# From the third block of 256 tokens, the last projection runs as Strassen's seven products of 2x2 blocks of g and w_out

**Trace summary.** One profiled execution on the slowest core, in us unless ns is written; L12 is line 12 of the kernel. 1 busy time (PEld: TensorE's weight loads), 2 busy tenths in 40 slices (PEclk: granted clock), 3 DMA queues, 4 the chain that ended last, 5 costly groups with the idle time before them and its releaser, 6 DMA issues.

```text
span 419.4 us, 9756 instructions
## 1 busy us (share of the span) xinstructions
PE 410.2 (98%) x3472; PEld 333.6 (80%) x3472; DVE 243.5 (58%) x716; ACT 213.8 (51%) x610; POOL 48.4 (12%) x97
## 2 busy tenths in 40 slices
PE   8799999999999999999999999999999999999996
PEld 7688888888888876537688888888888888888885
DVE  4568888778778786305686444444444444353532
ACT  4878878777677731004585343433434343434341
POOL 2333133233213310200000000000000000000000
PEclk9999999999999999999999999999999999999999
DMA  9968989899699798999701000010101000010101
GB/s 176 256 187 247 260 248 236 250 235 274 178 234 263 243 335 314 390 386 396 290 2 51 0 31 21 0 50 0 50 0 50 0 21 29 0 50 0 50 0 52
DMA packets 76164, 61.37 MB, mean 146 GB/s; under 512 B 57952, under 2 KB 57952, under 8 KB 76128
## 3 DMA queue, kind: packets, MB, share of 16 engines
q1 hardware_dynamic: 74032, 60.37, 48.1%
q10 hardware_dynamic: 2096, 0.52, 0.7%
HBM read 56.16 MB, written 4.72 MB: 145 GB/s over the span
## 4 chain that ended last, share of the span: by engine, by line
PE 93%; ACT 4%; issue 1%; DVE 1%; POOL 0%; POOLq 0%
PE probs_turned L1277 23%; PE out_turned L1277 22%; PE scores L997 7%; PE probs_turned L1006 5%; PE scores L1263 4%; PE out_turned L1022 4%; PE routes L1050 4%; PE out_turned L1026 3%; PE scores L1172 3%; PE scores L1197 3%; ACT probs L526 3%; PE turns L1037 2%; PE turns L959 2%; PE probs_turned L1317 1%; PE routes L976 1%
## 5 line engine op out<-in xcount | busy, mean ns | idle before, releaser
L898 DVE SCALAR_TENSOR_TENSOR g<-u,scores 128x512 f32<-128x512 f32 x71 | 48.9, 688 | 97.4 <-ACT u L590 97.4
L595 ACT ACTIVATE g_hi<-g 128x512 fp32r<-128x512 f32 x71 | 44.9, 632 | 110.0 <-PE out_turned L1277 109.9
L526 ACT ACTIVATE probs<-probs,rowmin 128x128 f32<-128x128 f32 (+1 forms) x160 | 61.9, 392 | 1.3 <-DVE rowmin L682 1.3
L1277 PE MATMUL probs_turned<-w_out_hi,g_hi 128*128 128x512 f32 x136 | 53.8, 396 | 0.0
L1277 PE MATMUL probs_turned<-w_out_lo,g_hi 128*128 128x512 f32 x136 | 53.0, 395 | 0.0
L1277 PE MATMUL probs_turned<-w_out_hi,g_lo 128*128 128x512 f32 x136 | 53.0, 389 | 0.0
L1277 PE MATMUL out_turned<-w_out_hi,g_hi 128*128 128x512 f32 x136 | 52.9, 389 | 0.0
L1277 PE MATMUL out_turned<-w_out_hi,g_lo 128*128 128x512 f32 x136 | 52.9, 389 | 0.0
L1277 PE MATMUL out_turned<-w_out_lo,g_hi 128*128 128x512 f32 x136 | 52.3, 389 | 0.0
L904 DVE TENSOR_TENSOR g_lo<-g,g_hi 128x512 fp32r<-128x512 f32 x71 | 48.6, 685 | 1.8 <-ACT g_hi L595 1.8
L590 ACT ACTIVATE u<-scores 128x512 f32<-128x512 f32 x71 | 41.4, 583 | 0.6 <-PE scores L1263 0.6
(11 more groups left out here) (189 smaller groups left out, 645.7 us busy)
## 6 DMA issues: line engine op xcount, KB each, us to landing
weight_ring<-in_moe_w_dram SPq DMA_DIRECT2D x30, 1024.0 KB, 7.9
out_dram<-y SPq DMA_DIRECT2D x18, 256.0 KB, 2.0
weight_ring<-in_moe_w_out_dram SPq DMA_DIRECT2D x8, 512.0 KB, 12.9
q_in<-in_q_dram SPq DMA_DIRECT2D x15, 256.0 KB, 4.7
k_in<-in_k_dram SPq DMA_DIRECT2D x14, 256.0 KB, 4.6
v_in<-in_v_dram SPq DMA_DIRECT2D x11, 256.0 KB, 5.0
weight_extra<-in_moe_w_dram SPq DMA_DIRECT2D x2, 1024.0 KB, 7.5
weight_ring<-in_moe_w_in_dram SPq DMA_DIRECT2D x8, 256.0 KB, 10.4
```

The lines of the kernel that those rows point to most:

```text
L526: act.activation(probs[0:R, m % 2, h, :], probs[0:R, m % 2, h, :], ACT.Exp, bias=rowmin[0:R, m % 2, h:h + 1], scale=-1.0, accum_out=rsum[0 ...
L595: act.activation(g_hi[:, p % 2, :], g_sb[:, p % 4, :], ACT.Copy).then_inc(ghi_ready, 1)
L898: dve.scalar_tensor_tensor(out=g_sb[:, p % 4, :], in0=u_sb[:, p % 2, :], scalar=6.0, in1=bank[p % 4], op0=ALU.min, op1=ALU.mult).then_inc( ...
L1277: return pe.matmul(bank[4 + kk][:, :], g[:, p % 2, i * CHUNK + kk * P:i * CHUNK + (kk + 1) * P], w[:, c, :], start=(p == 0 and i == 0 and ...
```

**Timings so far.**

- time, median of 3 runs (lowest to highest): 421.79 us (421.2 to 422.23)
- span of the profiled execution, its granted TensorE clock: 419.4 us, 0.999
- TensorE busy over the span: 98%
- VectorE, ScalarE, GpSimd busy over the span: 58%, 51%, 12%
- from 355 to 380 us: TensorE, VectorE, ScalarE, GpSimd busy: 25.00, 11.94, 9.75, 0.00 us of 25

**Computes.**

```python
# attention and the soft mixture before it: x is c @ slot_out, with 32 slots
def _moe2_ref(x, w_in, w_out) -> np.ndarray:      # x 2304 x 512, w_in 512 x 2048, w_out 2048 x 512
    h = x @ w_in
    relu6 = np.clip(h + 3.0, 0.0, 6.0)
    g = h * relu6 / 6.0
    return (g @ w_out).astype(np.float32)
```

**Patch.** Blocks 0 and 1 stay as they are. From block 2 on, the 2x2 blocks of g (token half, feature half) and of w_out (feature half, output half of 256) are combined by Strassen's scheme into seven products, each 128x128 by 128x256, and each again in three parts (hi·hi, hi·lo, lo·hi): 21 products 256 wide stand for 12 that are 512 wide. The sums of w_out blocks are made once, on GpSimd, and split by ScalarE (high_sums) and VectorE (low_sums) during block 1. The sums of g are made in every group: one by VectorE (row_summed), and three by GpSimd in two instructions (differences). The splits of g cover seven blocks of 128 columns instead of four. g has two buffers instead of four, and h two banks instead of four, computed three groups ahead. At the end of a block the seven results, in six banks, are copied and combined by ScalarE, VectorE and GpSimd, and in the last block by ScalarE and VectorE.

```diff
     u_sb = place("u", [P, 2, 2 * CHUNK], early + 8192)
-    g_sb = place("g", [P, 4, 2 * CHUNK], early + 12288)
-    g_hi = place("g_hi", [P, 2, 2 * CHUNK], early + 20480, f32r)
-    g_lo = place("g_lo", [P, 2, 2 * CHUNK], early + 24576, f32r)
+    g_sb = place("g", [P, 2, FACTORS + 2, P], early + 12288)
+    g_lo = place("g_lo", [P, 2, FACTORS * P], early + 21504, f32r)
+    g_hi = place("g_hi", [P, 2, FACTORS * P], tail + 9216, f32r)
     y_sb = place("y", [P, 2, D], early + 28672)
     wc = place("wp_compact", [P, 2, WCOLS], early + 28672, f32r)
+    sums_at = ring_at + SPARE_SLOT * SLOT
+    t_sum = place("w_sums", [P, FPAIRS, FORMS, CHUNK], sums_at)
+    t_lo = place("w_sums_lo", [P, FPAIRS, FORMS, CHUNK], sums_at, f32r)
+    t_hi = place("w_sums_hi", [P, FPAIRS, FORMS, CHUNK], sums_at + FPAIRS * FORMS * CHUNK * 4, f32r)
+    m34 = place("m34", [P, 2 * CHUNK], tail + 16384)
+    m56 = place("m56", [P, 2 * CHUNK], tail + 18432)
+    m7 = place("m7", [P, CHUNK], tail + 20480)
+    rest = place("rest", [P, CHUNK], tail + 21504)
     ctx = ExitStack()
...
@@ -295,7 +315,44 @@
         def hidden_bank(n, p, i):
             if isinstance(n, int) and n == 0 and i == 1:
                 return bank[5][:, CHUNK:2 * CHUNK]
+            if not (isinstance(n, int) and n < FPAIRS * PLAIN):
+        M3, M4, M5, M6 = (6, 3), (0, 2), (1, None), (4, 1)
+        M1, M2, M7 = (5, 4), (2, None), (3, 0)
+        M3_BANK, M4_BANK, M5_BANK, M6_BANK, M12_BANK, M7_BANK = 6, 7, 2, 3, 4, 5
+        def factor_bank(p):
+            return bank[p % 2]
+        def w_form(part, p, factor, form):
+            if form is None:
+                w = (w_hi, w_lo)[part]
+                return w[:, 2 * p, CHUNK:2 * CHUNK] if factor == 1 else w[:, 2 * p + 1, 0:CHUNK]
+            return (t_hi, t_lo)[part][:, p, form, :]
...
@@ -487,6 +544,78 @@
                 pool.memset(pick[:, :, i:i + 2, :].bitcast(f32), 0.0).then_inc(late_zeroed, 1)
             pool.tensor_copy(pick[:, :, 2:4, :], ident[:, :].rearrange("p (j s) -> p j s", s=SLOTS)
                              .unsqueeze(2).broadcast_to([P, QUADS, 2, SLOTS])).then_inc(picked, 1)
+            def sum_weights(p):
+                raw, sums = raw_blocks(p), t_sum[:, p, :, :]
+                pool.wait_ge(wout_in[p], 16)
+                pool.tensor_tensor(sums[:, 0:2, :], raw[:, 0:4:2, :], raw[:, 1:4:2, :], ALU.add).then_inc(w_summed, 1)
+                pool.tensor_tensor(sums[:, 2:4, :], raw[:, 0:2, :], raw[:, 2:4, :], ALU.subtract)\
+                    .then_inc(w_summed, 1)
+                pool.tensor_tensor(sums[:, 4, :], raw[:, 1, :], raw[:, 2, :], ALU.add).then_inc(w_summed, 1)
+            def differences(n, p):
+                g = g_sb[:, p % 2]
+                pool.wait_ge(gated, n + 1)
+                pool.tensor_tensor(g[:, 4:6, :], g[:, 1:9:7, :], g[:, 0:8:7, :], ALU.subtract).then_inc(diffed, 1)
+                pool.tensor_tensor(g[:, 6, :], g[:, 1, :], g[:, 7, :], ALU.add).then_inc(diffed, 1)
+            def add_m56(m):
+                s = m - PLAIN + 1
+                for copied in (m3_copied, m5_copied, m6_copied):
+                    pool.wait_ge(copied, s)
+                for kk in range(2):
+                    pool.wait_ge(y_out[kk], 16 * m)
+                pool.tensor_tensor(y_second, m56[:, :].rearrange("p (k x) -> p k x", x=CHUNK),
+                                   m34[:, 0:CHUNK].unsqueeze(1).broadcast_to([P, 2, CHUNK]), ALU.subtract)\
+                    .then_inc(m56_added, 1)
+            def rest_of_second(m):
+                s = m - PLAIN + 1
+                pool.wait_ge(m12_added, s)
+                pool.tensor_tensor(rest[:, :], y_row[0][:, 0:CHUNK], y_row[1][:, 0:CHUNK], ALU.subtract)\
+                    .then_inc(rest_step, 1)
+            def end_second(m):
+                s = m - PLAIN + 1
+                pool.wait_ge(rest_step, 2 * s - 1)
+                pool.wait_ge(m56_added, s)
+                pool.tensor_tensor(y_row[1][:, CHUNK:2 * CHUNK], y_row[1][:, CHUNK:2 * CHUNK], rest[:, :], ALU.add)\
+                    .then_inc(y_copied[1], 1)
+            def rest_of_first(m):
+                s = m - PLAIN + 1
+                pool.wait_ge(m7_copied, s)
+                pool.wait_ge(y_copied[1], m + 1)
+                pool.tensor_tensor(rest[:, :], m7[:, :], m56[:, 0:CHUNK], ALU.add).then_inc(rest_step, 1)
+            def end_first(m):
+                s = m - PLAIN + 1
+                pool.wait_ge(rest_step, 2 * s)
+                pool.tensor_tensor(y_row[0][:, 0:CHUNK], y_row[0][:, 0:CHUNK], rest[:, :], ALU.subtract)\
+                    .then_inc(y_copied[0], 1)
+            def chunk(m, first):
+                for p in range(FPAIRS):
+                    differences(FPAIRS * m + p, p)
+                    if not first and p == 1:
+                        add_m56(m - 1)
+                    if not first and p == 2:
+                        rest_of_second(m - 1)
+                    if not first and p == 3:
+                        end_second(m - 1)
+                    if not first and p == 4:
+                        rest_of_first(m - 1)
+                    if not first and p == 5:
+                        end_first(m - 1)
+            pool.wait_ge(wc_done, 3)
+            for p in range(FPAIRS):
...
             def high(n, p):
                 act.wait_ge(gated, n + 1)
                 wait(act, fp_done, n - 1)
-                act.activation(g_hi[:, p % 2, :], g_sb[:, p % 4, :], ACT.Copy).then_inc(ghi_ready, 1)
+                act.activation(g_hi[:, p % 2, 0:2 * CHUNK], plain_g(p), ACT.Copy).then_inc(ghi_ready, 1)
+            def high_factors(n, p):
+                act.wait_ge(row_summed, n - FPAIRS * PLAIN + 1)
+                act.wait_ge(diffed, 2 * (n - FPAIRS * PLAIN) + 2)
+                act.wait_ge(fp_done, n - 1)
+                act.activation(g_hi[:, p % 2, :], g_sb[:, p % 2, 1:1 + FACTORS, :].rearrange("p b x -> p (b x)"),
+                               ACT.Copy).then_inc(ghi_ready, 1)
+            def high_sums(p):
+                act.wait_ge(w_summed, 3 * (p + 1))
+                if p == 0:
+                    act.wait_ge(lo_split, GC)
+                    act.wait_ge(fp_done, 1)
+                act.activation(t_hi[:, p, :, :], t_sum[:, p, :, :], ACT.Copy).then_inc(t_hi_ready, 1)
+            def copy_m3(m):
+                s = m - PLAIN + 1
+                act.wait_ge(m3_done, s)
+                for kk in range(2):
+                    act.wait_ge(y_copied[kk], m)
+                act.activation(m34[:, 0:CHUNK], bank[M3_BANK][:, 0:CHUNK], ACT.Copy, scale=1.0 / 6.0)\
+                   .then_inc(m3_copied, 1)
+            def copy_m4(m):
+                act.wait_ge(m4_done, m - PLAIN + 1)
+                act.activation(m34[:, CHUNK:2 * CHUNK], bank[M4_BANK][:, 0:CHUNK], ACT.Copy, scale=1.0 / 6.0)\
+                   .then_inc(m4_copied, 1)
+            def copy_m5(m):
+                act.wait_ge(m5_done, m - PLAIN + 1)
+                act.activation(m56[:, 0:CHUNK], bank[M5_BANK][:, 0:CHUNK], ACT.Copy, scale=1.0 / 6.0)\
+                   .then_inc(m5_copied, 1)
+            def copy_m6(m):
+                act.wait_ge(m6_done, m - PLAIN + 1)
+                act.activation(m56[:, CHUNK:2 * CHUNK], bank[M6_BANK][:, 0:CHUNK], ACT.Copy, scale=1.0 / 6.0)\
+                   .then_inc(m6_copied, 1)
+            def copy_m7(m):
+                act.wait_ge(fp_done, FPAIRS * (m + 1))
+                act.activation(m7[:, :], bank[M7_BANK][:, 0:CHUNK], ACT.Copy, scale=1.0 / 6.0).then_inc(m7_copied, 1)
...
+            def chunk(m, first, last):
+                for p in range(FPAIRS):
+                    n = FPAIRS * m + p
+                    high_factors(n, p)
+                    if p == 0:
+                        if first:
+                            out_rows(m - 1)
+                        else:
+                            copy_m3(m - 1)
+                            copy_m4(m - 1)
+                    if not (last and p >= FPAIRS - 2):
+                        relu(n + 2, (p + 2) % FPAIRS)
+                    if p == 0 and not first:
+                        copy_m5(m - 1)
+                        copy_m6(m - 1)
+                    if p == 1 and not first:
...
@@ -640,10 +831,17 @@
                 split_high((n + 1) % FPAIRS)
                 if n == 1:
                     copy_combine(4)
-            with act.Fori(1, CHUNKS - 1) as m:
-                chunk(m, False)
-            chunk(CHUNKS - 1, True)
-            out_rows(CHUNKS - 1)
+            for m in range(1, PLAIN):
+                plain_chunk(m)
+            relu(FPAIRS * PLAIN + 1, 1)
+            chunk(PLAIN, True, False)
+            with act.Fori(PLAIN + 1, CHUNKS - 1) as m:
+                chunk(m, False, False)
+            chunk(CHUNKS - 1, False, True)
+            copy_m3(CHUNKS - 1)
+            copy_m4(CHUNKS - 1)
+            copy_m5(CHUNKS - 1)
+            copy_m6(CHUNKS - 1)
...
```

(156 more changed lines are left out.)

32 lines of the change are left out of this document (25 added, 7 removed).

**Predicted.** TensorE was taken as the last stage's only link, if the feeding engines keep pace. Gain 17 us, less 8 for GpSimd's work, 6 for w_out sums and 0.3 for the tail: about 3 us gained, 419 us, between 408 and 432.

**Effect.** Slower: a run takes 3.0% more time than it did.

The changed kernel took 434.55 us (434.36 to 435.0) against 422.01 us of the kernel before in the same measurement: a ratio of 1.0303, with a 95% interval of 1.0273 to 1.0333. It is 12.5 us slower. The profiled execution has a span of 432.9 us at a granted TensorE clock of 0.993.

What follows compares the result with a forecast made beforehand.

Steps and rivals of the forecast that it cites:

- The mechanism: GpSimd passes beside VectorE instructions with two SBUF inputs: taken as exclusive, since one took 0.29 us alone, 0.50 us beside GpSimd.
- the price of the sums of w_out: While GpSimd sums w_out, about 3 us for each of 8 groups, VectorE is busy splitting: 6 us of stall.
- The gross gain: Last stage, TensorE: 21 short products bring a group from 2.98 to about 2.68 us; 56 groups give back 17 us.
- The cost within the groups: GpSimd's differences and block-end combinations partly delay VectorE: 1.2 us a block in all, 8 us.
- The end: The tail of the kernel was to get 0.3 us longer.
- The other side: If every GpSimd pass delays VectorE in full, a group takes 3.1 us, the kernel about 432 us; slower had chance 0.41.

**Why the prediction was wrong.**

The prediction was 419 us, in a range of 408 to 432, with faster as the likelier outcome; the kernel took 434.55 us, 12.5 us more than before. The main cause is that GpSimd's sums over SBUF and VectorE's two-input instructions over SBUF shut each other out, above all in the first two blocks (a block is 256 tokens in 8 groups): with the sums of w_out on GpSimd added to the kernel before and nothing else, it took 10.75 us more (432.14 against 421.39), and with only these sums turned into pure writes the changed kernel took 422.67 us. Point by point:

- **The mechanism was named, and it was right.** The prediction took from one VectorE instruction of the attention stage, 0.29 us alone and 0.50 us beside a GpSimd pass, that the two exclude each other. With GpSimd's sums of g replaced by writes of about the length that the sums have undisturbed, VectorE's split of g fell from 1.47 to 1.09 us and the kernel to 424.13 us. The Trainium skill ("SBUF — State Buffer", section "SBUF: two separate sides") says that whichever of the two starts first holds the shared port pair for its whole instruction, and that this concerns two-input VectorE instructions only against a GpSimd instruction that reads SBUF. By that rule, the trace agrees on both halves: 1.3 us for 0.69 beside reading passes; 1.09 us beside pure writes and 1.08 us with no sum of g on GpSimd.
- **The step that failed most is the price of the sums of w_out.** It was put at 6 us of stall in blocks 0 and 1; it was 13.1 us by the start of block 2. The prediction saw that VectorE is busy splitting there, but not how little slack that leaves (in the kernel before it was busy for 8.80 of the 9 us from 213.5 to 222.5, where the splits of w_out and of g meet), nor that GpSimd, which waits for nobody there, runs pass behind pass. Nearly each of VectorE's 22 splits of 512 columns between 205 and 245 us met such a pass and waited for what was left of it: 0.6 us on average and up to 1.1 us, beside passes that take 1.30 and 0.74 us undisturbed. That is 13 us of waiting (22 x 0.6), and of the kernel's time 10.75 us where these sums were all that was added. The added splitting of the sums has a small share: with the sums turned into writes, 1.2 us of the 13.1 were left.
- **The gross gain was too large.** Twenty-one products were priced at 0.116 to 0.1175 us each, read off runs of two and four in the kernel before, and gave 17 us. In an undisturbed stream they take 0.120 us: a group is 2.76 us instead of the expected 2.68, 0.22 us less than before, 12.3 us in all. An error of 3% on the group is one of 27% on the gain (0.22 us for 0.30), because the gain is a difference of two nearly equal sums.
- **The cost within the groups was about right.** It was put at 1.2 us a block, for the waits of VectorE in the groups and the combinations at a block's end together. Blocks of the new products begin 23.37 us apart where 22.08 us (8 x 2.76) was possible: 1.3 us. Against 23.84 us before, 0.47 us a block were left to gain.
- **The end cost 1.7 us more, not 0.3.** From the start of the last product to the end of the last combination it took 1.1 us before and 2.8 us after, as six VectorE instructions stand in a row, five of them started behind the last product:

```profile
426.57 0.69 DVE L1138 TENSOR_TENSOR y<-m,m 128x512 f32<-128x512 f32 x1 [2.16 <-ACT m L762]
426.76 0.28 PE L1623 MATMUL out_turned<-w_sums_hi,g_lo 128*128 128x256 f32 x1
427.18 0.68 DVE L1128 SCALAR_TENSOR_TENSOR y<-probs_turned,m 128x512 f32<-128x512 f32 x1
427.90 0.42 DVE L1143 TENSOR_TENSOR rest<-y 128x256 f32<-128x256 f32 x1
428.36 0.42 DVE L1147 TENSOR_TENSOR y<-y,rest 128x256 f32<-128x256 f32 x1
428.70 0.41 DVE L1150 SCALAR_TENSOR_TENSOR m<-out_turned,m 128x256 f32<-128x256 f32 x1
429.15 0.43 DVE L1153 TENSOR_TENSOR y<-y,m 128x256 f32<-128x256 f32 x1
```

- **The other side was named for the wrong place.** The prediction gave 432 us for the case that every GpSimd pass delays VectorE in full, and saw it in the groups of the new products, at 3.1 us each. They took 2.85 us within a block and 2.92 us on average (23.37 / 8); the greater loss came before them.

The corrected sum: 12.3 us of possible gain, less 13.1 before block 2, 9 in the blocks (1.3 us each) and 1.7 at the end, is 11.5 us lost, against 12.5 measured. Of the rest, 0.3 us lies in the first block of new products, which took 23.7 us for 23.37; the remainder was not traced. With both kinds of GpSimd sums turned into writes the kernel took 412.44 us, 9.1 us under the kernel before: that is what the seven products bring if nobody has to wait for their sums. Paying for them without collisions, by VectorE alone where it has slack and by GpSimd only during the gates, left 2.6 us (419.1 against 421.74).

What stays open: with the sums on VectorE, TensorE still stalls by 0.5 to 0.7 us at the starts of blocks 1, 2 and 3, and by 0.9 us more in the next two groups of block 3, where the new products begin. In the kernel of 419.1 us only the first of these stalls is gone.

**What to carry to other kernels.**

An idle GpSimd is no free helper if it reads SBUF: before work is given to GpSimd, look at which two-input VectorE instructions on SBUF run at that time and at how much slack VectorE has there, and charge each of them what is left of the GpSimd pass that it meets (0.6 us on average here, beside passes of 1.30 and 0.74 us). If the work must go there, cut it into short passes and release each by a semaphore so that it meets VectorE instructions that read PSUM; the same combinations took 9 us less in this way (431.02 against 440.07). And where a change trades one long matmul for shorter ones, price a long stream of the short ones, since the gain is the small difference of two large sums.

**What the runs showed of the hardware.**

- The wait for the other engine is inside the record and counts as busy: a GpSimd sum of one column had 0.42 us beside a VectorE sum, and a sum of 128 columns 1.30 us behind a split. Undisturbed, an estimated 0.18 and 0.46 us would be due, from the two lengths in the next point. No releaser is given for such a wait, so the chain of waits named GpSimd's sum and "issue" where the cause lay in the pairing. The sign of it is a duration that does not fit the shape.
- GpSimd's two-input pass without a collision took 0.74 us for 256 columns and 1.30 us for 512. The Trainium skill ("GPSIMD Engine Reference", section "3.1 Elementwise — side-by-side cycle accounting") gives about 2.6 cycles an element at 1.2 GHz; the step of 0.56 us between these two is 2.2 ns an element, and agrees.
- Products of 128x128 by 256 columns followed each other every 0.120 us, those by 512 mostly every 0.227 us, both at a granted clock of 1.00, the level of 2.4 GHz: halving the width leaves about 13 ns of fixed cost for each, here with a load of weights ahead of every product.
